# Banded attention and two gated convolutions on one core: the work of the head dealt anew to the engines

**Profiler page.** One profiled execution on the slowest core, in us unless ns is written; L12 is line 12 of the kernel. 1 busy time (PEld: TensorE's weight loads), 2 busy tenths in 40 slices (PEclk: granted clock), 3 DMA queues, 4 the chain that ended last, 5 costly groups with the idle time before them and its releaser, 6 DMA issues.

```text
span 452.0 us, 9605 instructions
## 1 busy us (share of the span) xinstructions
PE 429.3 (95%) x3344; PEld 403.6 (89%) x3344; DVE 313.8 (69%) x1121; ACT 282.0 (62%) x906; POOL 88.9 (20%) x125
## 2 busy tenths in 40 slices
PE   3989789989999999999999999999999999999997
PEld 3767569978899999999999999999899999999987
DVE  7666987888784768475974777477685676747750
ACT  2896765675667764586666864487666875276132
POOL 2021349874001400050000410022000220014000
PEclk9999999999999999999999999999999999999999
DMA  8968200012111012201211012111211000000002
GB/s 194 280 208 241 70 8 18 1 46 63 40 44 40 0 48 73 77 0 48 73 46 65 1 48 71 45 34 49 70 48 41 25 2 1 23 32 2 1 13 93
DMA packets 38928, 25.81 MB, mean 57 GB/s; under 512 B 22752, under 2 KB 35040, under 8 KB 38880
## 3 DMA queue, kind: packets, MB, share of 16 engines
q1 hardware_dynamic: 38880, 25.20, 19.7%
HBM read 20.47 MB, written 4.72 MB: 56 GB/s over the span
## 4 chain that ended last, share of the span: by engine, by line
PE 69%; DVE 15%; ACT 11%; issue 4%; DVEq 0%; ACTq 0%
PE bank L908 16%; PE bank L909 16%; PE bank L910 16%; PE bank L847 7%; PE bank L884 6%; PE bank L857 5%; ACT conv L528 2%; PE bank L956 2%; DVE gate L773 2%; DVE probs L664 2%; ACT bank L519 2%; DVE probs L632 2%; DVE conv L715 2%; ACT probs L466 2%; ACT conv L534 1%
## 5 line engine op out<-in xcount | busy, mean ns | idle before, releaser
L908 PE MATMUL bank<-g_hi,w_hi 128*128 128x288 f32 x384 | 120.8, 315 | 0.0
L909 PE MATMUL bank<-g_lo,w_hi 128*128 128x288 f32 x384 | 113.2, 295 | 0.0
L910 PE MATMUL bank<-g_hi,w_lo 128*128 128x288 f32 x384 | 113.1, 295 | 0.0
L433 POOL TENSOR_TENSOR g_lo<-conv,g_hi 128x288 fp32r<-128x288 f32 x64 | 53.0, 829 | 296.9 <-ACT g_hi L541 296.9
L908 PE MATMUL bank<-x_hi,w_hi 128*128 128x290 f32 (+1 forms) x352 | 104.6, 297 | 2.1 <-DVE x_lo L779 0.9
L909 PE MATMUL bank<-x_lo,w_hi 128*128 128x290 f32 (+1 forms) x352 | 104.0, 296 | 0.0
L910 PE MATMUL bank<-x_hi,w_lo 128*128 128x290 f32 (+1 forms) x352 | 103.7, 295 | 0.0
L715 DVE SCALAR_TENSOR_TENSOR conv<-bank,taps,conv 128x288 f32<-128x288 f32 (+1 forms) x128 | 65.6, 514 | 53.9 <-ACT conv L528 53.5
L466 ACT ACTIVATE probs<-probs,neg_max 128x192 f32<-128x192 f32 (+2 forms) x144 | 61.9, 431 | 36.2 <-DVE neg_max L632 35.5
L908 PEld LDWEIGHTS bank<-g_hi,w_hi 128*128 128x128 f32 x384 | 72.2, 188 | 0.8 <-issue 0.5
L910 PEld LDWEIGHTS bank<-g_hi,w_lo 128*128 128x128 f32 x384 | 72.2, 188 | 0.0
(11 more groups left out here) (53 smaller groups left out, 561.2 us busy)
## 6 DMA issues: line engine op xcount, KB each, us to landing
w_raw<-panels SPq DMA_DIRECT2D x12, 512.0 KB, 5.7
y_t<-y_sb SPq DMA_DIRECT2D x32, 144.0 KB, 1.7
q_tile<-q_t SPq DMA_DIRECT2D x32, 128.0 KB, 3.0
k_all<-k_t SPq DMA_DIRECT2D x16, 256.0 KB, 3.4
v_tile<-v_tiles SPq DMA_DIRECT2D x16, 256.0 KB, 2.7
q_tile<-q_t SPq DMA_DIRECT2D x8, 64.0 KB, 2.4
k_all<-k_t SPq DMA_DIRECT2D x4, 128.0 KB, 2.7
v_tile<-v_tiles SPq DMA_DIRECT2D x4, 128.0 KB, 2.5
```

The costliest lines, as they stand in the source:

```text
L433: pool.tensor_tensor(g1_lo[:, m, :], conv[n % DEPTH][:, :], g1_hi[:, m, :], ALU.subtract).then_inc(g1_lo_done, 1)
L908: pe.matmul(out, w_hi[:, p, col:col + P], hi(k), start=start, stop=False)
L909: pe.matmul(out, w_hi[:, p, col:col + P], lo(k), start=False, stop=False)
L910: last = pe.matmul(out, w_lo[:, p, col:col + P], hi(k), start=False, stop=stop)
```

**Old kernel.**

| stretch, us | PE busy | DVE busy | ACT busy | POOL busy | what runs |
|---|---|---|---|---|---|
| 5 to 10 | 3.27 | 3.94 | 1.54 | 0.00 | first scores |
| 20 to 30 | 8.06 | 6.76 | 9.62 | 2.45 | head |
| 40 to 50 | 8.85 | 9.81 | 7.98 | 2.98 | woven beats |
| 50 to 60 | 8.76 | 8.37 | 7.24 | 1.93 | woven beats |
| 70 to 80 | 9.31 | 8.81 | 3.77 | 10.00 | down, split of `w_in` |
| 80 to 100 | 18.15 | 16.66 | 15.02 | 15.46 | chunk 1 |
| 140 to 200 | 60.00 | 41.75 | 39.96 | 10.34 | steady chunks |
| 430 to 452 | 18.46 | 5.75 | 5.90 | 0.00 | last products and stores |

**Task.**

```
scores = q @ k.T / 8 - slope_h * (i - j), kept where 0 <= i - j < 128
x = softmax(scores) @ v                      # heads side by side: 4 x 576 x 512
h = relu(x @ w_in); gate = sigmoid(conv3(h)) # depthwise, centred
x2 = (h * gate) @ w_out
gate2 = sigmoid(conv5(x2))                   # depthwise, causal
y = (gate2 * (x2 @ w_val)) @ w_out2
```

**Modification.**

- VectorE no longer zeroes `probs` and `probs_t`; GpSimd does, behind the identity.
- The first tile of queries and keys is loaded in two parts, two pairs of heads each; the first weight panel is loaded behind the second tile. VectorE makes half of the bias before the first scores and half behind them.
- In the head, the copies of odd steps are made by VectorE.
- ScalarE rounds the `w_out` panels in halves in the first eight beats, and the last four panels after `w_in`; GpSimd only subtracts. VectorE's subtraction of a half panel stands ahead of the beat's taps.
- The low part of finished attention rows (from the fourth tile on) is subtracted one step later.
- In the last chunk, three quarters of the second `val` product run ahead of the last quarter of the first.

```diff
+                for part in (slice(0, 2), slice(2, PAIRS)) if tile == 0 else (slice(0, PAIRS),):
+                    done = qk_first if part.stop == 2 else qk_loaded[tile % 2]
...
             load_queries_and_keys(0)
             load_values(0)
-            load_panel(0)
             load_queries_and_keys(1)
             load_values(1)
+            load_panel(0)
...
+            pool.wait_ge(identity_made, 1)
+            for r in range(RING):
+                pool.memset(probs[r][:, SEEN:2 * P], 0.0).then_inc(probs_zeroed, 1)
+            for turned_probs in probs_t:
+                pool.memset(turned_probs[:, P:3 * P], 0.0).then_inc(probs_zeroed, 1)
...
             def beat(c, j, step):                      # GpSimd
-                if c == 0 and j < P_VAL - P_OUT:
-                    round_panel(P_OUT + j)
...
-                if c == 0 and j in (DOWN0 + P_OUT, DOWN0 + P_OUT + 1):
-                    split_panel(P_VAL + j - DOWN0 - P_OUT)
-                if c == 1 and j in (KW + 2, KW + 6):
-                    split_panel(P_OUT2 + (j - KW) // 4)
+                if c == 0 and DOWN0 + P_OUT <= j < DOWN0 + P_OUT + PANELS - P_VAL:
+                    tail_low(P_VAL + j - DOWN0 - P_OUT)
...
             def slot(step):                            # ScalarE
-                turned_rows(step)
+                if not copied_by_vector(step):         # step < FIRST and step % 2 == 1
+                    turned_rows(step)
...
+            def w_out_high(i):
+                n, at = P_OUT + i // 2, i % 2 * (PANEL // 2)
+                act.wait_ge(panel_loaded[n], 16)
+                act.copy(w_hi[:, n, at:at + PANEL // 2], w_raw[:, n, at:at + PANEL // 2]).then_inc(w_out_rounded, 1)
+            def tail_high(n):
+                act.wait_ge(panel_loaded[n], 16)
+                act.copy(w_hi[:, n, :], w_raw[:, n, :]).then_inc(tail_rounded, 1)
...
+                if c == 0 and j < 2 * (P_VAL - P_OUT):
+                    w_out_high(j)
...
             def slot(step):                            # VectorE
                 guard(after(step, 1))
                 scores(kept_now(step), 0)
                 invert(after(step, 1))
                 scores(kept_now(step), 1)
+                if copied_by_vector(step):
+                    turned_rows(step)
                 normalise(after(step, 1), 0)
                 normalise(after(step, 1), 1)
+                late_rows(step)
...
+                if c == 0 and 1 <= j < 1 + 2 * (P_VAL - P_OUT):
+                    low_of_panel(j - 1)
                 if j <= KW:
                     up_beat(c, j)
-                if c == 0 and 1 <= j < 1 + 2 * (P_VAL - P_OUT):
-                    low_of_panel(j - 1)
...
-            for hp in range(PAIRS):
-                make_bias(hp)
+            make_bias(0)
+            make_bias(1)
...                                                    # scores of steps 0 and 1
+            make_bias(2)
+            make_bias(3)
...
+                if c < LAST or m > 1:                  # TensorE, val
+                    part(m, range(KM)).then_inc(val_done, 1)
+                elif m == 0:
+                    for k in range(KM - 1):
+                        pe.wait_ge(x2_lo_done, KM * c + k + 1)
+                        part(0, [k])
+                    part(1, range(KM - 1))
+                    pe.wait_ge(x2_lo_done, KM * (c + 1))
+                    for n in range(2):
+                        part(n, [KM - 1]).then_inc(val_done, 1)
```

More of the change, by code:

```diff
@@ L140, in attention_and_gated_convolutions @@
         o_ps = banks[7]
+        qk_first = sem("qk_first")
         qk_loaded = [sem(f"qk_loaded{s}") for s in range(2)]
@@ L154, in attention_and_gated_convolutions @@
         seam_split = sem("seam_split")
-        w_rounded = sem("w_rounded")
+        w_out_rounded = sem("w_out_rounded")
+        tail_rounded = sem("tail_rounded")
         w_halves_split = sem("w_halves_split")
@@ L165, in attention_and_gated_convolutions @@
         copied = sem("copied")
+        lone_copied = sem("lone_copied")
         mixed = sem("mixed")
@@ L222, in blocks_of, with outer_blocks, copied_by_vector, copies_of @@
             return {0: (1, 2), FULL: (0, 1)}.get(t, (0, 1, 2))
+        def outer_blocks(to):
+            return (to[:, :].rearrange("p (a s) -> p a s", s=P)[:, 0:4:3, :],
+                    t_ps[:, 0:4 * P].rearrange("p (a s) -> p a s", s=P)[:, 0:3:2, :])
+        def copied_by_vector(step):
+            return step < FIRST and step % 2 == 1
+        def copies_of(engine_is_vector, step):
+            return sum(1 for n in range(step + 1) if copied_by_vector(n) == engine_is_vector)
         def width_of(t):
@@ L315, in load_queries_and_keys @@
                 reach(sp, scores_done, PAIRS * (tile - 1))
[L316 to L322, removed]
+                for part in (slice(0, 2), slice(2, PAIRS)) if tile == 0 else (slice(0, PAIRS),):
+                    done = qk_first if part.stop == 2 else qk_loaded[tile % 2]
+                    for h in range(2):
+                        rows = slice(HEAD * h, HEAD * h + HEAD)
+                        sp.dma_start(q[rows, part, 0:w // SUB, h, :],
+                                     q_in[tile, rows, part, 0:w].rearrange("p a (u i) -> p a u i", i=SUB)).then_inc(
+                                         done, 16)
+                    sp.dma_start(k_all[:, part, P * t:P * t + w], k_in[tile, :, part, 0:w]).then_inc(done, 16)
             def load_values(tile):
@@ L413, in low_pieces, with tail_low @@
                                        w_hi[:, n, at:at + PIECE], ALU.subtract).then_inc(done, 1)
-            def split_panel(n):
-                round_panel(n)
-                pool.wait_ge(w_rounded, 2 * (n - P_OUT) + 2)
+            def tail_low(n):
+                pool.wait_ge(tail_rounded, n - P_VAL + 1)
                 low_pieces(n, w_split)
@@ L484, in turned_rows @@
                 if 0 < t < FULL:
-                    act.copy(to[:, :].rearrange("p (a s) -> p a s", s=P)[:, 0:4:3, :],
-                             t_ps[:, 0:4 * P].rearrange("p (a s) -> p a s", s=P)[:, 0:3:2, :])
+                    act.copy(*outer_blocks(to))
                     act.copy(to[SUB:P, P:2 * P], t_ps[SUB:P, P:2 * P])
@@ L584, in beat @@
                     seam_high()
+                if c == 0 and j < 2 * (P_VAL - P_OUT):
+                    w_out_high(j)
                 if c == 0 and DOWN0 <= j < DOWN0 + P_OUT:
                     w_in_high(j - DOWN0)
+                if c == 0 and DOWN0 + P_OUT <= j < DOWN0 + P_OUT + PANELS - P_VAL:
+                    tail_high(P_VAL + j - DOWN0 - P_OUT)
                 if c > 0 and 0 <= j - VAL0 < KM:
@@ L605, in _ @@
                 dve.memset(q_tile[s][0:HEAD, :, :, 1, :], 0.0).then_inc(q_zeroed, 1)
[L606 to L610, removed]
             def make_bias(hp):
@@ L685, in low_of_panel, with turned_rows @@
                 cols = slice(at, at + PANEL // 2)
-                dve.wait_ge(w_rounded, i + 1)
+                dve.wait_ge(w_out_rounded, i + 1)
                 dve.tensor_tensor(w_lo[:, n, cols], w_raw[:, n, cols], w_hi[:, n, cols],
                                   ALU.subtract).then_inc(w_halves_split, 1)
+            def turned_rows(step):
+                _, t, _ = where(step)
+                dve.wait_ge(turned, step + 1)
+                reach(dve, mixed, step - T_RING + 1)
+                to = probs_t[step % T_RING]
+                if t > 0:
+                    dve.tensor_copy(*outer_blocks(to))
+                    dve.tensor_copy(to[SUB:P, P:2 * P], t_ps[SUB:P, P:2 * P])
+                else:
+                    dve.tensor_copy(to[:, 3 * P:4 * P], t_ps[:, 2 * P:3 * P])
+                dve.tensor_copy(to[0:SUB, 2 * P:3 * P], t_ps[0:SUB, P:2 * P]).then_inc(lone_copied, 1)
             def slot(step):
@@ L694, in slot, with rows_low, late_rows @@
                 scores(kept_now(step), 1)
+                if copied_by_vector(step):
+                    turned_rows(step)
                 normalise(after(step, 1), 0)
                 normalise(after(step, 1), 1)
+                late_rows(step)
                 scores(kept_early(step), 0)
                 scores(kept_early(step), 1)
-            def close(step):
[L701 to L707, removed]
+            def rows_low(step):
+                _, t, _ = where(step)
+                w = width_of(t)
+                dve.wait_ge(x_hi_done, step // PAIRS + 1)
+                dve.tensor_tensor(x_lo[:, :, P * t:P * t + w],
+                                  o_ps[:, :].rearrange("p (k s) -> p k s", k=PAIRS)[:, :, 0:w],
+                                  x_hi[:, :, P * t:P * t + w], ALU.subtract).then_inc(x_lo_done, 1)
+            def late_rows(step):
+                if step is not None and step % STEPS not in (0, FIRST) and step % PAIRS == 0 and step // PAIRS > PLAIN:
+                    rows_low(step - 1)
+            def close(step):
```

(44 more changed lines are left out.)

**Predicted.** It took TensorE to have no idle time in the steady chunks, so only the first 100 us and last 22 us could give. Terms 1.3 + 2.0 + 0.5 + 1.2 = 5.0 us gave 448.9 us, range 446.0 to 451.6.

**Outcome.** New time over old: 0.9948, so faster.

The changed kernel took 451.19 us (median of 7 runs, 451.07 to 452.65) against 453.86 us (median of 7, 453.57 to 454.34). The ratio is 0.9948, with a 95% interval of 0.9935 to 0.9960: faster by 2.7 us, about half of the 5.0 us that were forecast. The profiled execution took 451.19 us with a span of 449.4 us.

The account below looks back on a forecast made before the run.

Parts of the forecast that it names:

- head: First ten steps, ScalarE the limit: half its copies leave, so about 1.7 us a step, 2.0 us gained in all.
- start: Before the first probabilities: no memsets, half the bias ahead, smaller first load; first scores about 1.8 us sooner, net 1.3 us.
- woven beats: VectorE's weight subtraction leaves the chain and GpSimd's roundings stop disturbing VectorE; 0.5 us gained in all.
- end: Last chunk: nine matmuls fill TensorE's wait for the last low piece, 429.08 to 431.16 us; 1.2 us gained.
- seam: Between the woven beats and chunk 1: the later panels fall where ScalarE has room (3.77 of 10 us), so nothing.
- later batches: Batches after chunk 1: the late row subtraction is worth nothing where TensorE is full.
- worst case: Roundings lengthen eight woven beats by 0.5 us each, VectorE's copies eat head and start gains: 456.7 us; slower 0.07.
- next limit: In the woven beats, ScalarE, busy about 3.0 of 3.9 us, gets half a panel a beat, 0.5 us, and limits.

**Why the prediction was wrong.**

It said 448.9 us and faster; the kernel took 451.19 us, faster by 2.7 us and not by 5.0. Its sum was start 1.3, head 2.0, woven beats 0.5, end 1.2. The end was right in size, the start and the woven beats were off in size, the head had the wrong sign, and two effects, one of 2.5 us and one of 4.4 us, were put down as nothing. That the kernel got faster at all is in part luck: the head and the seam together cost 5.7 us, and without the 4.4 us that the prediction didn't count it would have been slower.

**The main cause: the head got 3.15 us longer where 2.0 us of gain were forecast.** With all copies put back on ScalarE and everything else left changed, the kernel took 448.28 us instead of 451.19, and the first `up` product was done 3.01 us sooner. The new order of the loads stayed in that kernel, so it is not what made the head longer. (448.28 lies close to the forecast of 448.9, but by other terms: the seam and the later batches.) The prediction read ScalarE's 9.62 busy of 10 us as a limit of throughput and divided the work: half of the copies leave, so the step gets shorter. But a chain of waits goes round every two steps: turn, ScalarE's three copies (0.92 us with issue), ScalarE's exponentials (0.90), VectorE's scores, the normalisation, the next even turn. The kernel before went round it like this (start us, us, what):

```profile
24.73 0.56 PE bank L857 x3
...
25.31 0.38 ACT probs_t L485
...
26.23 0.97 ACT probs L466 x4
...
27.39 0.34 DVE probs L632
...
28.08 0.47 DVE probs L664 x2
...
28.69 0.52 PE bank L857 x3
```

After the change the even step still carries both of ScalarE's parts. The odd step's copies, now on VectorE, stand in its queue between the scores and the normalisation, and so add 0.94 us of copies (29.12 to 30.06 us) to a loop that had no VectorE copies. It went from 3.96 us before to 4.69. In the window of 20 to 30 us, every engine had room to spare after the change:

```profile
20.00:30.00 10.00, 6.98 (x62) 5.33 (x60) 7.26 (x42) 6.61 (x27) 0.00 (x0) 1.00 0.77 186
```

(TensorE 6.98, weight loads 5.33, VectorE 7.26, ScalarE 6.61, GpSimd 0.00 us of 10.) Nothing was full, and the stretch was slower than with ScalarE at 9.62: the failed step is to take a busy share for the price, without following the loop. The prediction had this order in its worst case, as VectorE's copies standing ahead of its normalisation, but priced the head without it.

**The start** gave 0.72 us of the 1.3. VectorE took up the first scores at 6.20 us and not at 7.83, 1.63 us sooner where about 1.8 were forecast; it now waited 1.12 us for TensorE, whose keys had landed at 4.85 us and not at 5.98. The mis-sized part is that wait: VectorE stood for TensorE again, 0.29 us, ahead of the second step's scores, and was through with the scores of both steps only 1.25 us sooner. The second half of the bias took back 0.5 us of that, as forecast.

**The woven beats** gave 2.04 us, four times the term. The claim that ScalarE would be the next limit was wrong. With the roundings put back on GpSimd the beats took 23.17 us, with them on ScalarE 23.39: where they were made hardly mattered to these beats. What gained was order on VectorE. With the half-panel subtraction put back behind the taps the beats were 1.26 us longer, and with the low attention rows subtracted at once they were 1.10 us longer. The two overlap a little, as together they are more than the 2.04. The weight subtraction also got cheaper, as it no longer runs beside GpSimd's subtraction; all eight of them, before and then after (min/median/max ns):

```profile
L687 DVE TENSOR_TENSOR w_lo<-w_raw,w_hi x8: 679/1052/1268, 41.1 to 64.6; 128x512 fp32r<-128x512 f32 x8
```

```profile
L706 DVE TENSOR_TENSOR w_lo<-w_raw,w_hi x8: 679/683/866, 41.5 to 64.7; 128x512 fp32r<-128x512 f32 x8
```

The Trainium skill ("SBUF — State Buffer", section "SBUF: two separate sides") says that a VectorE operation with two inputs in SBUF and a GpSimd operation that reads SBUF take turns at one port pair, each blocking the other for its whole length. The rows agree: 0.68 us alone, and 1.25 us at 48.05 us before, beside GpSimd's subtraction of 0.80 us from 47.96 on.

This is the order again and not GpSimd's roundings, which the prediction named: with the half-panel subtraction put back behind the taps, and no rounding on GpSimd, four of the eight again took 1.18 to 1.26 us; with the roundings on GpSimd and the new order, one of the eight took 1.09 us and the others 0.68. In the head GpSimd's roundings did disturb VectorE: put back there, they stretched two normalisations from 0.54 to 1.08 us, once.

**The seam and chunk 1**, from the last woven beat to the last `up` product of chunk 1, cost 2.52 us, and the prediction had nothing there, on the ground that ScalarE was busy for only 3.77 of 10 us. Two things changed at once. ScalarE's last roundings, and behind them VectorE's last subtraction, delayed the last copies of the attention rows, so that TensorE stood for 2.60 us (1.11 before). The chain of the changed kernel, then TensorE's row before and its row after:

```profile
64.10 0.53 ACT w_hi L531
...
64.65 0.38 DVE w_lo L706
...
65.44 0.45 DVE conv L766
...
66.67 0.26 ACT probs_t L502
```

```profile
65.91 0.60 PE L884 MATMUL bank<-probs_t,v_tile 128*64 128x64 f32 x8 [1.11 <-ACT probs_t L492]
```

```profile
67.14 0.60 PE L941 MATMUL bank<-probs_t,v_tile 128*64 128x64 f32 x8 [2.60 <-ACT probs_t L503]
```

With the roundings back on GpSimd that idle time was 1.75 us, with the subtraction back behind the taps 1.52 us, so both have a part in it.

And GpSimd, free of rounding, was given four panels of subtraction in a row behind `w_in`, ahead of chunk 1's gated rows. The chain of the changed kernel, and TensorE's wait at its end:

```profile
68.83 22.34 POOL w_lo L428 x32
91.17 0.78 POOL g_lo L448
...
92.03 0.50 ACT conv L549
```

```profile
94.99 0.40 PE L965 MATMUL bank<-x_hi,w_hi 128*128 128x288 f32 x1 [1.61 <-DVE conv L766]
```

Before, GpSimd was through with its panels and took up the gated rows at 87.64 us. Undoing one of the two gave nothing: with only the roundings put back on GpSimd the kernel took 451.73 us, with only the last panels moved behind the gated rows 451.83 us, no better than the changed kernel's 451.19. With both undone, on top of the copies, it took 446.98 us against 448.28 with the copies alone: 1.3 us for the pair. That the pair is worth as much with the copies as changed, no run shows. Of the 2.52 us about 1.0 is left even then (32.73 us against 31.74 before). A part of it may be the clock, which fell there and had not in the kernel before: the one run without a fall took 0.5 to 0.8 us less than the three others. The rest has no cause that a run showed.

**The later batches** gave 4.36 us, the largest gain, and the prediction said in so many words that the late subtraction is worth nothing where TensorE is full. It read that from one window, 140 to 200 us. That window holds no such wait; they stand in other chunks, at 111, 124, 217, 230, 323 and 336 us, and the kernel before shows them:

```profile
214.60 0.69 DVE L705 TENSOR_TENSOR x_lo<-bank,x_hi 128x512 fp32r<-128x512 f32 x1 [3.03 <-ACT x_hi L502]
...
216.97 0.33 PE L857 MATMUL bank<-identity,probs 128*128 128x128 f32 x1 [0.31 <-DVE probs L664]
```

Two such waits of 0.31 us stand in each later batch. The two stretches that hold the last two pairs became 1.1 us shorter each, so more than the idle time shown was won. In the changed kernel the normalisation comes first (215.57 us) and the subtraction behind it (217.01), and the turn is not waited for. With the subtraction put back at once, chunks 2 to 7 took 316.42 us against 312.50 changed and 316.86 before: 3.9 of the 4.36 us are shown to be this one move. Why it is worth more than the idle time in the rows stays open.

**The end** gave 1.16 us, as forecast (1.2). The forecast read the chain of waits as if TensorE had stood from 429.08 to 431.16 us. TensorE had worked on until about 430.3 and stood for 0.90 us; with its first matmul behind that, 0.40 us and not 0.29, this is about all that there was to win. Three quarters of the second product, nine matmuls or 1.2 us, happen to be just as long.

**What to carry to other kernels.**

A busy share of 96% doesn't say that an engine's work is the price of a step: follow the chain once round from an instruction to its next turn, and ask which stations the change takes out of that loop and which it puts in. Here the copies given to VectorE lengthened two steps from 3.96 to 4.69 us. Work given to a second engine lands at a place in its queue, and if what the loop waits for stands behind it, it is added and not divided. A subtraction that nobody waits for soon belongs behind the one that somebody waits for; moving one such instruction by a slot, in batches where TensorE seemed full, gave 3.9 us, more than any other part of the change. And two edits that each give nothing alone (451.73 and 451.83 us against 451.19) aren't shown to be worthless: as a pair, on top of another edit, they gave 1.3 us.

**What the runs showed of the hardware.**

TensorE's granted clock fell behind idle times of a length that also passed without a fall. In the changed kernel, windows of 2 us (TensorE, weight loads, VectorE, ScalarE, GpSimd busy, then the granted clock):

```profile
68.00:70.00 2.00, 2.00 (x12) 2.00 (x11) 1.06 (x6) 2.00 (x4) 1.37 (x3) 0.59 0.40 131
70.00:72.00 2.00, 2.00 (x11) 2.00 (x11) 0.00 (x0) 0.92 (x1) 2.00 (x4) 0.55 0.00 0
```

The matmuls started 0.24 us apart and not 0.13 from 68.5 to 71.6 us, half speed, the lower of the two levels (1.2 GHz against 2.4 GHz), about 1.3 us after TensorE had ended an idle time of 2.60 us. That is about 14 matmuls at 0.11 us more each, 1.5 us. Little of it reached the end: with the copies put back, three runs had the mean clock that goes with such a fall (0.996; 448.09 to 448.66 us) and the fourth had 1.00 (448.34 us). The chain of waits ran over GpSimd's subtractions there, from 68.83 to 91.17 us. Behind 1.75 us of idle time there was no fall with the roundings on GpSimd alone, and one with three parts undone. With the low attention rows subtracted at once, the clock fell at 22 us behind idle times of 0.86 and 0.65 us, while in the changed kernel 0.91 and twice 1.34 us passed without a fall in the same stretch.

The granted clock of 1.00 that the profiles give for the first 13 us does not fit their matmuls. In the kernel before, the matmuls of the scores (192 columns) started 0.32 us apart from 11.9 to 14.2 us and 0.16 us apart from 15.9 us on, so TensorE was at half speed at the start, and the 1.00 given there for the whole execution holds only behind it. In the changed kernel the step to 0.16 us came at 13.8 us. Where it came later than that, with the half-panel subtraction behind the taps or with the last panels moved, the turn of the fifth step started at 17.1 us and not at 16.48: 0.6 us between executions that neither edit explains. The Trainium skill ("TensorE: Matmul & The Clock Gate", section "What's actually happening") says that the throttled state is the default and activity releases it; the falls behind idle time, and the half speed at the start, agree.
